# Two projection layers on Trainium2: the up projection of a whole block ahead of a seven-product down projection

### Which function is being tuned?

```python
x = attention(q, k, v)                    # (2304, 512), float32
h = x @ w_in                              # first layer, w_in (512, 2048)
x = np.where(h > 0, h, np.exp(np.minimum(h, 0)) - 1) @ w_out      # w_out (2048, 512)
h = x @ moe2_w_in                         # second layer, same shapes
r = np.maximum(h, 0.0)
out = (s * (r * r) + b) @ moe2_w_out
```

### What was edited?

Of each layer's three blocks the first stays woven as before; in it the kernel also makes the four sums of each slot's output weights, splits all seven and keeps them in DRAM. In the other two blocks (four in all) the up projection of all eight slots comes first and leaves its activations in SBUF; then the down projection is made product by product, seven products of eight steps, 6 matmuls of 384 columns a step in the first layer and 9 of 256 columns in the second. The sums of activations that these products need are made by Pool, and split by ACT and DVE once for each product. Up and down weights come through a ring of four 1 MB buffers. Products are now accumulated in PSUM in a new order, so that DVE makes three additions and ACT four copies for a slot, where there were seven additions and one copy. The block after a late part starts its first products in the last down product.

```diff
-    ORDER = (1, 6, 7, 5, 3, 4, 2)
+    ORDER = (1, 5, 6, 3, 7, 2, 4)
     PROD = len(ORDER)
+    ON_A = (1, 6, 7, 4)
+    FRESH = (1, 5, 2)
+    RING = 4
+            ring = sbc("ring", [P, RING, 8 * KO], F32R)
+            gr = sbc("gr", [P, FP, 2, TH], F32R)
+            graw = sbc("graw", [P, 2, 2, FP, TH])
 # SyncE: first (woven) block of each layer
+            def keep_w_out(sl):
+                sp.wait_ge(wo_split, woven_number(sl) + 1)
+                w = wo[:, sl % 2].bitcast(F32)
+                sp.dma_start(kept_at(sl, 4, 6), w[:, :, :, 0:KO]).then_inc(wo_stored[sl % 2], 16)
+                sp.dma_start(kept_at(sl, 6, 7), w[:, :, 1:2, KO:2 * KO]).then_inc(wo_stored[sl % 2], 16)
+            def keep_w_sums(sl):
+                sp.wait_ge(wt_split, woven_number(sl) + 1)
                 for x in range(2):
+                    h, i = divmod(pair_of(sl), HALF)
+                    sp.dma_start(wo_kept[layer_of(sl), 0:WS, h, :, x, i, :].rearrange("k p c -> p k c"),
+                                 wt[:, x].bitcast(F32)).then_inc(wt_stored, 16)
+            def load_down(blk, m, h):
+                n = unit_number(blk, 2 * FP + 2 * m + h)
+                ring_free(n)
...
+                sp.dma_start(ring[:, n % RING, :].bitcast(F32),
+                             wo_kept[layer, W_KEPT[ORDER[m]], h].rearrange("p x i c -> p (x i c)")
+                             ).then_inc(ring_loaded[n % RING], 16)
 # Pool
+            def sum_operand(blk, m, j):
...
+                    pool.wait_ge(op_split, pairs_to(blk, m - 1, j))
+                    x, y, op = {6: (z, a11, ALU.subtract), 3: (a12, z, ALU.subtract), 7: (a11, a21, ALU.subtract)}[k]
+                pool.tensor_tensor(z, x, y, op).then_inc(op_sum, 1)
 # TensorE
+            def operand_product(blk, m, p):
...
+                if p % 2 == 0:
+                    pe.wait_ge(op_split, pairs_to(blk, m, p // 2))
...
+                    for e in range(2):
+                        for q, (a, x) in enumerate(((0, 0), (0, 1), (1, 0))):
+                            mm = pe.matmul(ps_d[:, b + e, 0:TH], w[:, a, i, e * P:(e + 1) * P], gr[:, p, x, :],
+                                           start=(fresh and q == 0), stop=(p == FP - 1 and q == 2), skip_group_check=True)
...
+            def late_part(blk):
...
+                for sl in range(first + 1, first + FP):
+                    product(sl, 1)
+                    product(sl, 5)
+                    product(sl - 1, 4)
+                    product(sl, 6)
+                    product(sl, 3)
+                    product(sl - 1, 2)
+                    product(sl, 7)
+                operand_product(blk, 0, 0)
+                product(first + FP - 1, 4)
+                product(first + FP - 1, 2)
+                for p in range(1, FP):
+                    operand_product(blk, 0, p)
+                for m in range(1, PROD - 1):
+                    for p in range(FP):
+                        operand_product(blk, m, p)
...
 # ACT, once for each pair of steps of each product
+            def hi_operand(blk, m, j):
...
+                else:
+                    act.wait_ge(op_used, pairs_to(blk, m - 1, j))
+                    if 1 <= m <= WS:
+                        act.wait_ge(op_sum, WS * PAIR * late_block(blk) + PAIR * (m - 1) + j + 1)
+                src = op_source(m, j).rearrange("p (u x) -> p u x", u=2)
+                act.activation(op_place(0, j), src, ACT.Copy).then_inc(op_hi, 1)
 # DVE, in the woven blocks
-                add(sl, 1, (1, 1), (0, 0), ALU.add)
-                add(sl, 2, (1, 0), (1, 1), ALU.add)
-                add(sl, 3, (0, 1), (1, 1), ALU.add)
-                add(sl, 3, (1, 1), (1, 0), ALU.add)
-                add(sl, 4, (0, 1), (0, 1), ALU.add)
-                add(sl, 5, (1, 0), (1, 0), ALU.subtract)
-                add(sl, 6, (0, 0), (0, 0), ALU.add)
+                    if split_next:
+                        sum_w_in(sl + 1)
+                    if p > 0:
+                        lo_g(sl - 1, 0)
+                    lo_w_out(sl)
+                    if split_next:
+                        lo_w_in(sl + 1, 0)
+                    add(sl, 3)
+                    sum_w_out(sl)
+                    add(sl, 7)
...
+                    add(sl, 2)
...
+                    lo_w_sums(sl)
...
+                    lo_g(sl, 1)
 # DVE, in the late parts
+            def lo_operand(blk, m, j):
+                dve.wait_ge(op_hi, pairs_to(blk, m, j))
+                src = op_source(m, j).rearrange("p (u x) -> p u x", u=2)
+                dve.tensor_tensor(op_place(1, j), src, op_place(0, j).bitcast(F32), ALU.subtract).then_inc(op_split, 1)
```

More of the change, by code:

```diff
@@ L91, in attention_moe_moe2 @@
         xs = [keep(f"xs_{x}", [P, PROD, 2, TH], F32R) for x in ("hi", "lo")]
-        wstage = [keep(f"wstage{i}", [P, 2, 1024]) for i in range(2)]
+        hsum = keep("hsum", [P, 2, 2, TB])
         sb = keep("sb", [P, 2])
@@ new lines, in unit_view, with loads_to, pairs_to, unit_done @@
+        def unit_view(n, count):
+            return ring[:, n % RING, 0:2 * count * KO].rearrange("p (x k c) -> p x k c", x=2, c=KO)
+        MADE_LATE = tuple(up_unit(sl, u) for sl in LATE for u in range(2))
+        def loads_to(n):
+            return sum(1 for i in range(n % RING, n + 1, RING) if i not in MADE_LATE)
+        def pairs_to(blk, m, j):
+            return PROD * PAIR * late_block(blk) + PAIR * m + j + 1
+        def unit_done(eng, n):
+            t, i = divmod(n, UNITS)
+            blk = (1, 2, 4, 5)[t]
+            if i < 2 * FP:
+                eng.wait_ge(made[3 if i % 2 == 0 else 2], seven(blk * FP + i // 2))
+            else:
+                eng.wait_ge(op_used, pairs_to(blk, (i - 2 * FP) // 2, 2 * (i % 2) + 1))
@@ L330, in fetch_w_in @@
[L330 to L337, removed]
+                s = woven_number(sl)
+                if s == 0:
+                    sp.wait_ge(scores_ready, PAIRS)
+                    sp.wait_ge(k_pooled, PAIRS)
+                elif s >= 2:
+                    sp.wait_ge(wt_sum, s - 1)
@@ new lines, in ring_free @@
+            def ring_free(n):
+                t, i = divmod(n, UNITS)
+                if t % 2 == 0 and i < RING:
+                    sl = (1 if t == 0 else 4) * FP - 2 + i // 2
+                    for k in (2, 4):
+                        sp.wait_ge(made[k], seven(sl))
+                    sp.wait_ge(wi_stored[sl % 2], 2 * 16 * (kept_before(sl) + 1))
+                    if i == RING - 1:
+                        sp.wait_ge(g_ready, 2 * FP * (t // 2 + 1))
+                else:
+                    unit_done(sp, n - RING)
+                    if n - RING in MADE_LATE:
+                        sp.wait_ge(late_stored[n % RING], 16)
@@ new lines, in kept_before, with load_up @@
+            def kept_before(sl):
+                return sum(1 for i in range(PLAIN, sl) if is_split(i) and i % 2 == sl % 2)
+            def load_up(sl, u):
+                n = up_unit(sl, u)
+                ring_free(n)
+                c = pair_of(sl)
+                home = layer_of(sl) * NB * FP + c
+                if block_of(sl) == 2 and c < PLAIN:
+                    sp.wait_ge(late_stored[up_unit(LATE[c], u) % RING], 16)
+                else:
+                    sp.wait_ge(wi_stored[home % 2], 2 * 16 * (kept_before(home) + 1))
+                count = (4, 3)[u]
+                sp.dma_start(ring[:, n % RING, 0:2 * count * KO].bitcast(F32), wi_kept[u][layer_of(sl), c]
+                             ).then_inc(ring_loaded[n % RING], 16)
@@ L392, in _, with store_quarter, woven_block @@
-            store(2 * NB - 1)
+            def store_quarter(blk, r, c, a, z):
+                at = (blk - NB) * TB + r * TH
+                rows = out[at + a * P:at + z * P, c * KO:(c + 1) * KO].rearrange("(j p) x -> p j x", p=P)
+                sp.dma_start(rows, q_place(blk, r, c)[:, a * KO:z * KO].rearrange("p (j x) -> p j x", x=KO)
+                             ).then_inc(q_stored, 16)
+            def woven_block(blk):
+                for sl in range(blk * FP, (blk + 1) * FP):
+                    last = sl % FP == FP - 1
+                    keep_w_out(sl)
+                    if sl + 2 < (blk + 1) * FP:
+                        load_w_out(sl + 2)
+                    if not last and is_split(sl + 1):
+                        keep_w_in(sl + 1)
+                    if sl + 3 in STAGED and block_of(sl + 3) == blk:
+                        load_w_in(sl + 3)
+                    keep_w_sums(sl)
+                    if blk == 0 and sl % FP == FP - 3:
+                        load_w_in(LATE[0])
+                    if blk == 0 and sl % FP == FP - 2:
+                        load_w_in(LATE[1])
+                    if last:
+                        for i in range(RING):
+                            load_up(sl + 1 + i // 2, i % 2)
@@ new lines, in product @@
+            def product(sl, k):
+                if woven(sl):
```

(156 more changed lines are left out.)

1019 lines of the change are left out of this document (715 added, 304 removed).

### What does the profiler show before the change?

The page is one execution under the profiler, slowest core; times in us unless marked ns, Lnnn a source line. Parts: engine busy times, 40 slices in busy tenths (PEclk is TensorE's granted clock), DMA queues, the critical chain, the costliest instruction groups (busy, mean ns, idle before and its releaser), DMA issues.

```text
span 880.1 us, 14881 instructions
## 1 busy us (share of the span) xinstructions
PE 854.5 (97%) x5660; PEld 778.2 (88%) x5660; DVE 620.6 (71%) x976; ACT 448.3 (51%) x928; POOL 66.6 (8%) x84
## 2 busy tenths in 40 slices
PE   5998799999999999999999999999999999999998
PEld 5887699999989999999999898998899889898997
DVE  7998887787776666765567887787755658655464
ACT  8999976545655344553445553434423235232332
POOL 5665510000000000000000000000000000000000
PEclk9999989999999999999999999999999999999999
DMA  8889925645525434344352554635544435535321
GB/s 193 194 189 202 190 89 190 205 156 192 214 88 218 174 119 180 132 168 155 111 212 72 200 174 153 236 136 198 209 179 151 172 108 191 203 135 188 108 84 72
DMA packets 44192, 143.94 MB, mean 164 GB/s; under 512 B 5120, under 2 KB 15200, under 8 KB 44128
## 3 DMA queue, kind: packets, MB, share of 16 engines
q1 hardware_dynamic: 44128, 143.07, 50.2%
HBM read 108.97 MB, written 34.08 MB: 163 GB/s over the span
## 4 chain that ended last, share of the span: by engine, by line
PE 84%; SPq 7%; issue 3%; DVE 2%; ACT 2%; DMA 2%; ACTq 0%
PE ps_h L603 37%; PE ps_y L639 22%; PE ps_y L632 21%; PE ps_h L552 2%; SPq L293 2%; DMA qbd<-in_qt 2%; SPq L304 1%; SPq L305 1%; SPq L300 1%; SPq L289 1%; DVE hsum L1110 1%; SPq L301 1%; DVE xs_lo L981 1%; PE ps_s L475 0%; SPq L306 0%
## 5 line engine op out<-in xcount | busy, mean ns | idle before, releaser
L1110 DVE TENSOR_TENSOR hsum<-hsum,ps_h 128x384 f32<-128x384 f32 x322 | 176.8, 551 | 166.7 <-PE ps_h L603 164.0
L603 PE MATMUL ps_h<-xs_hi,wc_hi 128*128 128x384 f32 x644 | 218.9, 340 | 1.7 <-DVE hsum L1110 1.5
L603 PE MATMUL ps_h<-xs_lo,wc_hi 128*128 128x384 f32 x644 | 217.3, 337 | 0.0
L603 PE MATMUL ps_h<-xs_hi,wc_lo 128*128 128x384 f32 x644 | 217.1, 337 | 0.0
L825 ACT ACTIVATE act_out<-act_out,sb 128x768 f32<-128x768 f32 x48 | 49.5, 1032 | 228.2 <-DVE act_out L1125 228.2
L603 PEld LDWEIGHTS ps_h<-xs_hi,wc_hi 128*128 128x128 f32 x644 | 121.2, 188 | 12.3 <-issue 1.5
L603 PEld LDWEIGHTS ps_h<-xs_lo,wc_hi 128*128 128x128 f32 x644 | 121.1, 188 | 8.9
L1131 DVE TENSOR_TENSOR g_lo<-act_out,g_hi 128x768 fp32r<-128x768 f32 x96 | 91.6, 954 | 49.6 <-ACT g_hi L836 49.5
L603 PEld LDWEIGHTS ps_h<-xs_hi,wc_lo 128*128 128x128 f32 x644 | 121.1, 188 | 0.0
L639 PE MATMUL ps_y<-wo_hi,g_hi 128*128 128x512 f32 x288 | 112.7, 391 | 1.5 <-ACT xsum L846 1.5
L639 PE MATMUL ps_y<-wo_hi,g_lo 128*128 128x512 f32 x288 | 114.0, 396 | 0.0
(11 more groups left out here) (91 smaller groups left out, 1097.4 us busy)
## 6 DMA issues: line engine op xcount, KB each, us to landing
wc_hi<-wc_kept SPq DMA_DIRECT2D x30, 896.0 KB, 4.5
wc_lo<-wc_kept SPq DMA_DIRECT2D x30, 896.0 KB, 6.5
wstage<-in_w_out SPq DMA_DIRECT2D x48, 512.0 KB, 3.5
wc_kept<-wc_hi SPq DMA_DIRECT2D x16, 896.0 KB, 3.6
wc_kept<-wc_lo SPq DMA_DIRECT2D x16, 896.0 KB, 6.3
wstage<-in_w_in SPq DMA_DIRECT2D x18, 512.0 KB, 7.1
kall<-in_kt SPq DMA_DIRECT2D x16, 288.0 KB, 4.7
qbd<-in_qt SPq DMA_DIRECT2D x32, 144.0 KB, 4.4
```

The costliest lines, as they stand in the source:

```text
L603: mm = pe.matmul(o, wc[a][:, sl % 2, W_SLOT[k], c * P:(c + 1) * P], xs[x][:, X_SLOT[k], c, :], start=(c == 0 and q == 0), stop=(c == 1 and ...
L1110: dve.tensor_tensor(part(sl, *out_at), part(sl, *in_at), ps_h[:, prod_number(sl, pos) % 2, 0:TH], op).then_inc(h_added, 1)
```

### What were the times without the change?

| what | value |
|---|---|
| measured time, median of three | 879.69 us |
| profiled execution's own span | 880.1 us |
| TensorE (PE) matmul busy | 854.5 us, 97% |
| DVE busy | 620.6 us, 71% |
| ACT busy | 448.3 us, 51% |
| Pool busy | 66.6 us, 8%, all in the attention stage |
| DMA | 143.94 MB, mean 164 GB/s |
| chain that ended last | PE 84%, DMA queue of SyncE 7%, issue 3%, DVE 2%, ACT 2%, DMA 2% |

### What was expected?

The prediction took TensorE to bound the kernel in all six blocks: 879.7 us less 33 us gives 847, plus 6 us for late parts and block changes and 4 us for woven blocks makes 857 us, range 848 to 876.

### Did it help?

The kernel now needs 2.5% more time.

The kernel takes 902.54 us (median of four runs, 897.82 to 904.07) against 879.61 us before: the ratio is 1.0252, with a 95% interval of 1.0226 to 1.0278. It is 23 us slower; the forecast was 857 us, 23 us faster.

What follows compares the result with a forecast made beforehand.

Steps and rivals of the forecast that it cites:

- 10 us lost: Losses set against the saving: 6 us for late parts with the changes of block, 4 us for the woven blocks.
- TensorE saves 33 us: Down projection in four blocks: 2,304 fewer columns a slot, 1.05 us each, 33 us over 32 slots, all on the path.
- just keeps up: Late parts: Pool's four sums of 768 columns, about 1.9 us each, take 7.6 us of a product's 8.4 us.
- the 6 us set down for the late parts: Chain between last up product and last activations outlasts covering steps by 1 to 2 us; with block changes some 6 us.
- the changes of block cost little: Transitions between blocks, counted together with the late parts' activation chain: some 6 us in all.
- the ring's mean demand, 250 GB/s: Late parts' weight loads: about 250 GB/s, above the busiest stretch's 215 GB/s at DMA share 0.58; should be met.
- the woven blocks lose 3 to 4 us: Woven blocks: 4.7 MB per 15.7 us slot, 300 GB/s, DVE about 14 us a slot; 3 to 4 us lost in all.
- The way to slower that was named: Woven blocks: small rows saturate DMA, 16 slots wait 3 us each; 900 us with late waits; slower by over 0.2%: 0.11.

Runs made afterwards that it cites:

- the fastest version: The changed kernel with the activation sums on DVE, ring loads issued earlier, and slot 24 and the first block's start reordered: 861.57 us, 0.9799 of the kernel before.

### Why was the prediction wrong?

The forecast was 857 us, 23 us faster: 33 us saved and 10 us lost. The kernel took 902.5 us, 23 us slower.

**The main cause.** The down projection did get cheaper by 33 us, and TensorE lost 57 us more than before in waits and at the low clock. Two things made most of that loss, each shown by a run. In the late down parts Pool's sums and DVE's subtractions ran one after the other: with the sums moved from Pool to DVE alone the kernel took 884.1 us, 18.4 us less. At the starts of the late parts the first weight loads stood in the queue behind stores: with these loads alone issued earlier it took 884.1 us, again 18.4 us less. With both, and one more load moved, it took 863.6 us, 16 us faster than the kernel before and 7 us above the forecast.

**That TensorE saves 33 us: right.** Six matmuls of 384 columns took 1.05 us and nine of 256 took 1.07 us, where six of 512 had taken 1.39 us. The saving is there in every stretch in which TensorE is full.

**That Pool "just keeps up": this step failed, and with it most of the 6 us set down for the late parts.** It priced Pool's sum of 768 columns (1.9 us) against TensorE's time, DVE's subtraction (0.95 us) against TensorE's time, and never the two against each other. In the trace the subtraction took 2.24 us in the products that Pool sums for and 1.03 us in the others, and Pool's sum took 2.47 us: a sum and a subtraction together came every 2.5 us, of which 0.95 is DVE's, against 2.09 us of TensorE for the two steps that they serve. With Pool only writing zeros, the same number of instructions at the same waits, the subtraction was back at 0.96 us and the time at 885.3 us; so it is Pool's reading of SBUF, and not its writing, that takes turns with a subtraction of two inputs from SBUF. The Trainium skill says this in "SBUF — State Buffer", section "Who interferes with whom": a DVE instruction with two SBUF inputs contends with a GpSimd instruction that reads SBUF, not with one that only writes it. By that rule the traces agree, 2.24 against 0.96 us. The price of Pool alone was sound: its 16 instructions of 512 columns before all took 1.26 to 1.27 us, and the shortest sum of 768 columns after took 1.81 us. But a sign of the turns stood in the profile before, in the attention stage:

```profile
104.86 2.34 POOL L443 TENSOR_TENSOR vd<-v 72x256 f32<-72x256 f32 x1
...
104.80 1.81 DVE L989 TENSOR_TENSOR xs_lo<-xy,xs_hi 128x768 fp32r<-128x768 f32 x2
```

Pool's instruction of this form took 0.73 us on the median of 16, and 2.34 us here, beside two subtractions of DVE that take 1.81 us. The turns also stretched the last function before the down part, 2.4 us where it takes 0.96, and TensorE waited 2.7 us in both late blocks of the first layer and ran at the low clock after it. By summing how much later than its columns ask each matmul starts, the late parts and their transitions cost 23 us; with the sums on DVE it was about 6, the size that the forecast had set.

**That the changes of block cost little: this failed as well.** The weights of the late parts come through four buffers, the ring. The forecast set the ring's mean demand, 250 GB/s, against what the DMA engines can move, and this part was right: in the down parts TensorE was full at 250 GB/s. But it did not ask when the first load can be issued. That load stood in SyncE's program behind a store of data that DVE makes last in the block. It was issued at 235.8 us, 1.4 us before TensorE ran dry, and landed 7.4 us later, with the DMA engines nearly full; TensorE waited 6.0 us, and 6.2 us at the same place of the second layer. With the wait goes a second price: TensorE had been idle for 6 us, the granted clock fell, and the first matmuls after came 0.32 us apart in place of 0.174 us (a granted clock of 0.83 and 0.75 in these two stretches of 20 us, that is 1.2 GHz for part of them). The two starts cost 17.3 us, 4.8 of it in the low clock. With the two loads issued 12 us earlier the first took 8.7 us to land, no less than before, and the waits and the low clock were both gone. A third load, that for slot 12 in the second block, stood behind the stores of slots 10 and 11 in the same way; that stretch lost 7.7 us.

**That the woven blocks lose 3 to 4 us: too low.** They lost 14 us, about 12 more than before the change. The first one lost 4.8 us at its start. The other lost 9.4 us at its first slot, which the forecast had not priced: the down projection that used to fill that slot is now made product by product before it, so TensorE has 7.4 us of work in it and DVE about 12 us. With the additions put first, the wait moved from the addition (2.7 us) to the next slot's weights (2.7 us), and the time stayed, 862.9 against 863.6 us.

**The way to slower that was named, small rows that fill the DMA engines: its 900 us was met by chance.** The woven block moved 284 GB/s with TensorE full. With the stores of 1 KB rows left out altogether, the fastest version stayed at 862.0 against 861.6 us; in its trace they had cost TensorE one wait of 1.4 us, and not 3 us in each of 16 slots.

What stays open: the load for slot 12, moved on top of the first loads, gave 2.3 us with overlapping ranges. Why the first woven block loses 4.8 us at its start is not shown: with other orders of DVE's and ACT's work there, the waits moved and the sum stayed at 5 us. That the second woven block is short of TensorE work at its first slot is argued from the two lengths, and no run gave it more. The gain from using Pool for only some of the sums was not tried.

### What carries over to other kernels?

When work moves to an engine that was idle, price it against the engine that it shares a path with, and not only against the bottleneck: look in the trace before for an instruction of the one whose length changes when the other runs. Here one engine that did the work of both was faster than the two that shared it. For each prefetch ask what is the last wait in front of its issue in the queue's program, and whether the time from there to its use covers the time to landing; a buffer that is free and an engine with room do not help a load that stands behind a store of late data. And a phase that is taken out of the weave can leave a neighbour with less TensorE work to cover the same work of the other engines; in this case the gaps cost twice, as a wait and as the low clock after it.

### What did the runs show of the hardware?

- A DVE subtraction with both inputs in SBUF, 128 x 768: 0.96 us with Pool at rest or only writing, 2.24 us on the mean (2.61 us at the longest) in the products where Pool's sums read SBUF. Pool's sum of the same size: 1.81 us at the shortest, 2.56 us on the median.
- DVE did its own work and Pool's, twice the instructions, in less busy time: 15.7 us of a stretch of 20, against 20.0.
- After 6 us without a matmul the next ones of 384 columns started 0.32 us apart, and about 4 us later 0.174 us again.
- A first load of 1 MB took 7.4 and 8.7 us, in two kernels, from issue to landing with the DMA engines nearly full.
- Stores with rows of 1 KB beside loads, 272 GB/s over 100 us of the second woven block, cost TensorE nothing: it was busy for 99.81 us with them and without. In the first woven block one wait of 1.4 us stood behind such a store.
